# Fused attention, gated layer and expert routing on one core: where weight pieces land, how slot rows are stored, and added products on TensorE

## The chip, the cores and the metric

One NeuronCore of one Trainium2 chip runs the whole program. The metric is the time of one execution on the device in microseconds; the profile of one execution is shown beside the timed runs. Inputs lie in the chip's memory (HBM), the engines work on SBUF, and TensorE's sums are in PSUM, eight banks of 128 x 512 float32.

## The reference

Three layers, one after the other, in float32:

```python
# attention of B=8 batches, H=8 heads, S=512 rows, Ns=32 slots, DH=64
a  = softmax(scale * x @ state.T);   xread = a  @ state      # rows read the slots
a2 = softmax(scale * state @ x.T);   sread = a2 @ x          # slots read the rows
h  = concat([xread, sread], axis=2)                          # 8 * 544 = 4352 tokens of 512
# gated layer
xn = h / sqrt(mean(h*h) + 1e-6) * rms_g
h  = (silu(xn @ w_gate) * (xn @ w_val)) @ w_out              # 512 -> 1536 -> 512
# routed experts, E=8, only for tokens with h @ w_skip > 0
e  = argmax(h @ w_router);  out = h + p[e] * (relu(h @ w1[e]) @ w2[e])
```

## The kernel before, in words

**Tiles.** A tile is one batch's 512 attention rows; tiles 0 to 7 (`t < B`) are followed by a ninth (`t == B`) with the 256 slot rows of all batches. Then come the expert tiles. Each tile of the gated layer has 12 blocks `f` of 128 hidden columns. `up(t, 0, f)` makes the gate product in bank `ps_g`, `up(t, 1, f)` the value product in `ps_v`, `down(t, f)` adds to the four banks `ps_o`. Each float32 product is done in three passes on a high and a low part (lines 440 to 442 and 461 to 463), so weights, `x` and hidden values all exist as a high part (a ScalarE copy) and a low part (a VectorE subtraction).

**Order.** Every engine runs a list written out by hand: between `up` and `down` of tile `t` stand 20 numbered slots, in which the attention of tile `t+1` goes on (`SEG_AT`: st, nat, a2t, a1t, srp, xr, for head group 0 and then 1). Slots 1, 3, 5, ... stand after a gate product, slots 0, 2, 4, ... after a `down`. Engines meet at semaphores only, and each takes its list in order, so a late instruction holds everything listed after it on its engine.

**First chain.** For tile 0 nothing can be overlapped. TensorE does, in this order and for both head groups: st (scores, after the columns of x have landed), nat (transposes), a1t (transposes of the softmax), xr (the read rows), a2t; then `turn_in` (16 transposes of the normalised rows); then `front(0)`: up(0,0,0), srp of group 0, up(0,1,0), srp of group 1, up(0,0,1). On the way VectorE does the softmax's sums (lines 891 to 917), `weight_low` of pieces 0 to 2, the squares (line 926) and `normalise` (line 939); POOL does one power (line 1363); ScalarE copies PSUM (line 682). `up(0,1,0)` also waits for the low parts of pieces 0 to 7 (`w_lo`), which VectorE makes at line 981.

**Weights.** The gated layer's weights come as 36 pieces of 128 x 512 (256 KB) in a fixed order `blocks`: 12 at the beginning (0 to 11), the rest in the slots of tile 0, `blocks_in(s)`: two in each of slots 0 to 4, then a `w_out` piece in every odd slot from 5 and two others in slots 6, 8 and 10. Each piece lands raw (`staged`), ScalarE copies its high part (`weight_high`, line 719), VectorE subtracts (`weight_low`, line 981). Pieces 0 to 11 land in nine places of `wrb`; from piece 12 on they land in three places of `y`, two pieces are asked for in advance, and the load of a piece waits until the piece three before it is split. In slot s, ScalarE and VectorE do the attention step, then the pieces of the slot, and only then `hidden(t, f)`, which TensorE's next value product needs (line 998 frees `ps_v`).

**SyncE** issues nearly all transfers, in one list: the columns and rows of tile 0, pieces 0 to 11, the attention inputs of tile 1 (`load_att(1)`, after srp of group 1), pieces 12 and 13, four stores of split `w_out` weights (`store_split`), `store_slots(0)`, and then the slots. `store_slots` issues eight stores of 8 KB for each batch, one for each head. In tile 7 one transfer (line 1525) brings all slot rows back. The router rows (2 MB, the same for all partitions) go to `wrb` in slot 3 of tile 0; the first reader is `logit` of tile 0's rows, in tile 1's slots.

Of the kernel before, what the change touches and what calls it, by code (L numbers as in the profile page):

```python
# [13 lines left out]
P = 128  # L14
# [11 lines left out]
def build(nc, x_rows, x_cols, state, state_cols, w_gate, w_val, w_out, rms_g, w_skip, w_router, w1, w2, router_rows, out):  # L26
# [41 lines left out]
    wo_split = nc.dram_tensor("wo_split", [F, 2 * D], F32, kind="Internal").ap()  # L68
    slot_rows = nc.dram_tensor("slot_rows", [B * NS, D], F32, kind="Internal").ap()

    top = ExitStack()
    with top:
# [224 lines left out]
        def blocks_for(which, f):  # L297
# [3 lines left out]
            return [w is w_ and (k, fb) == (KD - 1, f // FB) for w, _, k, fb in blocks].index(True) + 1  # L301

        def staged(b):

            if b < N_FIRST - KD:
                return wrb[:, b % (1 + E), :], w_ld0[b % (1 + E)], (b // (1 + E) + 1) * 16
            i = b - (N_FIRST - KD)
            return y[:, i % NW, 0:BANK], w_ld[i % NW], (i // NW + 1) * 16

# [12 lines left out]
        def split_into(b):  # L322
# [3 lines left out]
            return [a[:, k, f * BANK:(f + 1) * BANK] for a in s]  # L326

        def blocks_in(s):
            return range(split_by[s - 1] if s else N_FIRST - KD, split_by[s])

        def blocks_ahead(s):
            return range(min(split_by[s - 1] if s else N_FIRST - KD, len(blocks) - 2) + 2,
                         min(split_by[s] + 2, len(blocks)))

        SEG_AT = [(0, "st"), (0, "nat"), (0, "a2t"), None, (0, "a1t"), (0, "srp"), (0, "xr"),
                  (1, "st"), (1, "nat"), (1, "a2t"), None, (1, "a1t"), (1, "srp"), (1, "xr")]
        SLOTS = 20
        N_FIRST = 4 * KD
        SLOT_OF_SQ, SLOT_OF_NORM = len(SEG_AT), len(SEG_AT) + 1
# [13 lines left out]
        def pe_program(pe):  # L353
# [138 lines left out]
            def front(t):  # L492
# [10 lines left out]
                up(t, 0, 1)  # L503

            pe.wait_ge(pool_set, N_SET)
            for seg in ("st", "nat", "a1t"):
                for g in range(G):
                    att(0, g, seg, together=True)
            for seg in ("xr", "a2t"):
                for g in range(G):  # L510
                    att(0, g, seg, together=True)
            pe.wait_ge(const_ld, 3 * 16)
            for k in range(KD):
# [140 lines left out]
        def act_program(act):  # L654
            def att(n, g, seg, together=False):
# [12 lines left out]
                elif seg == "a2t":  # L668
                    act.wait_ge(att_pe[g], at_pe(n, "a2t"))
                    act.activation(a2, ps_c[:, :], ACT.Copy).then_inc(att_act[g], 1)  # L670
                elif seg == "srp":
                    act.wait_ge(att_dve[g], at_dve(n, "r2"))
                    act.wait_ge(att_pe[g], at_pe(n, "srp"))
                    if n:
                        act.wait_ge(slot_st[g], n * HG * 16)
                    act.activation(srs[g][:, :], ps_c[:, 0:DH], ACT.Copy, scale=st_2[:, 3:4]).then_inc(att_act[g], 1)
                elif seg == "xr":
                    for q, ps in enumerate((ps_b, ps_a)):
                        act.wait_ge(att_pe[g], at_pe(n, f"xr{q}"))
                        if g == 0 and q == 0 and n:  # L680
                            act.wait_ge(xt_ps, k_at(n - 1, KD - 1))
                        act.activation(xn[:, :, g * GW + q * P:g * GW + (q + 1) * P],
                                       ps[:, :].rearrange("p (c k) -> p c k", c=CH), ACT.Copy).then_inc(att_act[g], 1)

            def squares(n):
# [3 lines left out]
                else:  # L689
                    act.wait_ge(slot8_ld, 16)  # L690
                for c in range(chunks_of(n)) if n else [2]:
# [648 lines left out]
        def pool_program(pool):  # L1340
# [43 lines left out]
            def set_late():  # L1384
                for g in range(G):
                    pool.wait_ge(slot_st[g], B * HG * 16)
                    pool.wait_ge(att_pe[g], B * len(ATT_PE))
# [63 lines left out]
        def sp_program(sp):  # L1451
# [25 lines left out]
            def load_block(b):  # L1477
                w, s, k, f = blocks[b]
                raw_w, landed, _ = staged(b)
                if b >= N_FIRST - KD + NW:  # L1480
                    sp.wait_ge(w_lo, b - NW + 1)
                elif 1 + E <= b < N_FIRST - KD:
                    sp.wait_ge(w_lo, b - E)
                sp.dma_start(raw_w, w[k * P:(k + 1) * P, f * BANK:(f + 1) * BANK]).then_inc(landed, 16)

            def store_slots(n):
                for g in range(G):
                    sp.wait_ge(att_act[g], at_act(n, "sr"))
                    for j in range(HG):
                        sp.dma_start(slot_rows[n * NS:(n + 1) * NS, (g * HG + j) * DH:(g * HG + j + 1) * DH],  # L1490
                                     srs[g][j * NS:(j + 1) * NS, :]).then_inc(slot_st[g], 16)

# [19 lines left out]
            def slot(t, s):  # L1512
# [8 lines left out]
                elif t == B - 1 and s == 1:  # L1521
                    for g in range(G):
                        sp.wait_ge(slot_st[g], B * HG * 16)
                    sp.wait_ge(xt_ps, k_at(t, KD - 1))
                    sp.dma_start(xn[:, 0:CS, :],
                                 slot_rows.rearrange("(c p) d -> p c d", p=P)).then_inc(slot8_ld, 16)
                if t == 0:
# [3 lines left out]
                    for b in blocks_ahead(s):  # L1531
                        load_block(b)
                    if s == 3:
                        load_router_rows()
# [25 lines left out]
            load_att(1)  # L1560
            for b in range(N_FIRST - KD, N_FIRST - KD + 2):
                load_block(b)
# [103 lines left out]
```

## Time and profile before

| what | value |
|---|---|
| timed runs | 1284.6, 1289.98, 1291.83 us; median 1289.98 |
| the profiled execution | 1285.54 us, of which 1283.7 us are the span of its instructions |
| TensorE busy | 1249.1 us, 97% of the span |
| VectorE, ScalarE, POOL busy | 685.1 (53%), 450.3 (35%), 87.8 us (7%) |
| chain that ended last | 91% TensorE, 3% VectorE, 2% SyncE's queue, 2% DMA |
| identity matrix written by POOL (line 1370) | ends at 1.67 us |
| all 13 set-up steps of POOL | end at 4.05 us |

### The profile page before, as it was taken

Reading aid. Unit: us, or ns where it says so; the run is one execution under the profiler, and the core shown is the slowest. Engines: PE = TensorE matmul, PEld = TensorE weight load, DVE = VectorE, ACT = ScalarE, POOL = GpSimd, SP = SyncE. Lnnn points to the kernel's source line nnn. Section 1 sums busy time; section 2 is a strip of 40 time slices with the busy share of each in tenths; the row PEclk is TensorE's granted clock in tenths of the full one; section 3 lists DMA queues with packets and bytes.
Section 4 is the critical chain, followed back from the end, with each engine's and each line's share of the span. In section 5 each row is a group of like instructions: output and inputs, shape, how many; then the busy total and the mean of one; then the engine's idle time right before and its main releaser. Section 6 shows DMA issues by size and latency. Waiting matters only on the chain.

```text
span 1283.7 us, 19966 instructions
## 1 busy us (share of the span) xinstructions
PE 1249.1 (97%) x6592; PEld 1018.3 (79%) x6593; DVE 685.1 (53%) x1552; ACT 450.3 (35%) x728; POOL 87.8 (7%) x113
## 2 busy tenths in 40 slices
PE   4989999999999999999999999999999999999997
PEld 3768877887887787788788778888898778888885
DVE  4554477357637645753763674475436633553533
ACT  3554333343333334333342433212314322342322
POOL 1000000100100010010001001001010011111111
PEclk7999999999999999999999999999999999999999
DMA  5554512431432152142135113222562642552521
GB/s 168 170 193 160 188 51 64 123 99 50 140 113 66 51 170 83 64 157 99 51 87 170 62 50 101 102 63 66 197 197 68 219 181 67 182 168 91 196 69 35
DMA packets 72440, 148.54 MB, mean 116 GB/s; under 512 B 19087, under 2 KB 27279, under 8 KB 72240
## 3 DMA queue, kind: packets, MB, share of 16 engines
q1 hardware_dynamic: 62704, 124.58, 30.1%
q0 software_dynamic: 6640, 17.49, 4.0%
q10 hardware_dynamic: 3024, 5.53, 1.4%
q8 instruction: 43, 0.70, 0.2%
q14 instruction: 29, 0.24, 0.1%
HBM read 117.77 MB, written 34.13 MB: 118 GB/s over the span
## 4 chain that ended last, share of the span: by engine, by line
PE 91%; DVE 3%; SPq 2%; DMA 2%; ACT 1%; issue 1%; DVEq 0%; POOL 0%; ACTq 0%; POOLq 0%
PE ps_v L440 7%; PE ps_g L440 7%; PE ps_v L442 7%; PE ps_v L441 7%; PE ps_g L442 7%; PE ps_o L461 7%; PE ps_o L462 7%; PE ps_o L463 7%; PE ps_g L441 7%; PE ps_o L611 3%; PE ps_o L613 3%; PE ps_o L612 3%; PE ps_g L589 2%; PE ps_g L590 2%; PE ps_g L591 2%; PE ps_v L591 2%
## 5 line engine op out<-in xcount | busy, mean ns | idle before, releaser
L992 DVE TENSOR_TENSOR hraw<-ps_g,hraw 128x512 f32<-128x512 f32 (+1 forms) x108 | 71.4, 661 | 192.4 <-ACT hraw L733 192.4
L440 PE MATMUL ps_v<-weights_sb 128*128 128x512 f32 (+1 forms) x432 | 169.0, 391 | 3.6 <-DVE hraw L998 3.6
L440 PE MATMUL ps_g<-weights_sb 128*128 128x512 f32 (+1 forms) x432 | 169.3, 392 | 1.2 <-DVE hraw L992 1.2
L741 ACT ACTIVATE h_hi<-hraw 128x512 fp32r<-128x512 f32 (+1 forms) x108 | 65.7, 608 | 287.1 <-DVE hraw L998 269.5
L442 PE MATMUL ps_v<-weights_sb 128*128 128x512 f32 (+1 forms) x432 | 164.0, 380 | 0.0
L442 PE MATMUL ps_g<-weights_sb 128*128 128x512 f32 (+1 forms) x432 | 163.9, 379 | 0.0
L441 PE MATMUL ps_v<-weights_sb 128*128 128x512 f32 (+1 forms) x432 | 163.8, 379 | 0.0
L441 PE MATMUL ps_g<-weights_sb 128*128 128x512 f32 (+1 forms) x432 | 163.7, 379 | 0.0
L1015 DVE SCALAR_TENSOR_TENSOR product<-y,wrb 128x512 f32<-128x512 f32 x252 | 160.3, 686 | 0.0
L461 PE MATMUL ps_o<-weights_sb,h_hi 128*128 128x512 f32 x408 | 160.3, 393 | 0.0
L463 PE MATMUL ps_o<-weights_sb,h_lo 128*128 128x512 f32 x408 | 158.9, 389 | 0.0
L462 PE MATMUL ps_o<-weights_sb,h_hi 128*128 128x512 f32 x408 | 158.9, 389 | 0.0
L733 ACT ACTIVATE hraw<-ps_g 128x512 f32<-128x512 f32 (+1 forms) x108 | 62.0, 574 | 205.3 <-PE ps_g L442 204.5
L1000 DVE TENSOR_TENSOR h_lo<-hraw,h_hi 128x512 fp32r<-128x512 f32 (+1 forms) x108 | 71.9, 665 | 79.8 <-ACT h_hi L741 79.8
L998 DVE TENSOR_TENSOR hraw<-ps_v,hraw 128x512 f32<-128x512 f32 (+1 forms) x108 | 71.2, 659 | 74.5 <-PE ps_v L442 74.3
L440 PEld LDWEIGHTS ps_v<-weights_sb 128*128 128x128 f32 x432 | 81.7, 189 | 25.4 <-issue 5.9
L440 PEld LDWEIGHTS ps_g<-weights_sb 128*128 128x128 f32 x432 | 81.6, 189 | 23.0 <-issue 5.9
L442 PEld LDWEIGHTS ps_v<-weights_sb 128*128 128x128 f32 x432 | 81.6, 189 | 16.0
L442 PEld LDWEIGHTS ps_g<-weights_sb 128*128 128x128 f32 x432 | 81.5, 189 | 16.0
L441 PEld LDWEIGHTS ps_v<-weights_sb 128*128 128x128 f32 x432 | 81.9, 189 | 13.9
L441 PEld LDWEIGHTS ps_g<-weights_sb 128*128 128x128 f32 x432 | 81.7, 189 | 13.9
L463 PEld LDWEIGHTS ps_o<-weights_sb,h_lo 128*128 128x128 f32 x408 | 76.6, 188 | 16.0
(256 smaller groups left out, 1934.4 us busy)
## 6 DMA issues: line engine op xcount, KB each, us to landing
weights_sb<-wo_split SPq DMA_DIRECT2D x96, 512.0 KB, 3.6
wrb<-in_w SPq DMA_DIRECT2D x24, 512.0 KB, 6.3
xt_in<-in_x_cols SPq DMA_DIRECT2D x16, 512.0 KB, 4.1
xa<-in_x_rows SPq DMA_DIRECT2D x16, 512.0 KB, 4.6
out<-y SPq DMA_DIRECT2D x8, 1024.0 KB, 6.0
wo_split<-weights_sb SPq DMA_DIRECT2D x12, 512.0 KB, 3.2
xres<-sorted_rows POOLq DMA_DIRECT2D x21, 257.0 KB, 3.0
xr<-sorted_rows ACTq DMA_DIRECT2D x21, 257.0 KB, 2.9
```

What stands on the lines that cost most here:

```text
L440: pe.matmul(ps[:, 0:w], whi, xhi, start=(k == 0), stop=False)
L441: pe.matmul(ps[:, 0:w], whi, xlo, start=False, stop=False)
L442: last = pe.matmul(ps[:, 0:w], wlo, xhi, start=False, stop=(k == KD - 1))
L461: pe.matmul(ps_o[c][:, :], hhi, whi, start=(f == 0), stop=False)
L462: pe.matmul(ps_o[c][:, :], hhi, wlo, start=False, stop=False)
L463: last = pe.matmul(ps_o[c][:, :], hlo, whi, start=False, stop=(f == FC - 1))
L733: act.activation(hraw[:, 0:w], ps_g[:, 0:w], ACT.Sigmoid).then_inc(sig, 1)
L741: act.activation(h_part(h_s[0], t, f), hraw[:, 0:w], ACT.Copy).then_inc(h_hi_done, 1)
L992: dve.tensor_tensor(hraw[:, 0:w], ps_g[:, 0:w], hraw[:, 0:w], ALU.mult).then_inc(gmul, 1)
L998: dve.tensor_tensor(hraw[:, 0:w], ps_v[:, 0:w], hraw[:, 0:w], ALU.mult).then_inc(hmul, 1)
L1000: dve.tensor_tensor(h_part(h_s[1], t, f), hraw[:, 0:w], h_part(h_s[0], t, f), ALU.subtract).then_inc(h_lo_done, 1)
L1015: dve.scalar_tensor_tensor(out=product[:, n % 2, :], in0=y[:, c, 0:D], scalar=1.0, in1=wrb[:, e, :], op0=ALU.mult, op1=ALU.mult, accum_out ...
```

## The change

Pieces that aren't late (`soon`: all but the `w_out` pieces from the fifth on) now land in the nine places of `wrb`, six in advance; the eight late ones use the three places of `y`, two in advance. The router rows follow in slot 12, when `wrb` has been read. The slot rows of a group are stored in one transfer, in another layout, and come back in eight transfers. TensorE gets 44 products `ones` x `identity` (`keep_busy`, 128 columns each) whose result in `ps_g` is overwritten unread, and in the first chain it waits for steps of other engines between them; st, nat and a1t are written out. These are the hunks, all but three that only change the count of a wait:

```diff
@@ -66,7 +66,7 @@
     sorted_rows = nc.dram_tensor("sorted_rows", [E * CAP, ROW], F32, kind="Internal").ap()
     wo_split = nc.dram_tensor("wo_split", [F, 2 * D], F32, kind="Internal").ap()
-    slot_rows = nc.dram_tensor("slot_rows", [B * NS, D], F32, kind="Internal").ap()
+    slot_rows = nc.dram_tensor("slot_rows", [B, G, HG, NS, DH], F32, kind="Internal").ap()
     top = ExitStack()
     with top:
@@ -300,12 +300,22 @@
             w_ = (w_gate, w_val)[which]
             return [w is w_ and (k, fb) == (KD - 1, f // FB) for w, _, k, fb in blocks].index(True) + 1
+        late = [b for b, (w, _, k, _) in enumerate(blocks) if w is w_out and k >= NWO]
+        soon = [b for b in range(len(blocks)) if b not in late]
         def staged(b):
-
-            if b < N_FIRST - KD:
-                return wrb[:, b % (1 + E), :], w_ld0[b % (1 + E)], (b // (1 + E) + 1) * 16
-            i = b - (N_FIRST - KD)
-            return y[:, i % NW, 0:BANK], w_ld[i % NW], (i // NW + 1) * 16
+            if b in late:
+                i = late.index(b)
+                return y[:, i % NW, 0:BANK], w_ld[i % NW], (i // NW + 1) * 16
+            i = soon.index(b)
+            return wrb[:, i % (1 + E), :], w_ld0[i % (1 + E)], (i // (1 + E) + 1) * 16
+        def place_free(b):
+            order, places = (late, NW) if b in late else (soon, 1 + E)
+            i = order.index(b) - places
+            return order[i] + 1 if i >= 0 else 0
         def rank_bank(t):
             return ps_a if t < B else ps_o[0][:, S // 2:S]
@@ -325,17 +335,23 @@
                 return [a[k % NWO] for a in s]
             return [a[:, k, f * BANK:(f + 1) * BANK] for a in s]
+        N_FIRST = 4 * KD
         def blocks_in(s):
             return range(split_by[s - 1] if s else N_FIRST - KD, split_by[s])
+        SLOT_OF_ROUTER = 12
+        LOADS_AHEAD, LATE_AHEAD = 6, 2
+        load_after = {b: min([i for i, n in enumerate(split_by) if b < n + (LATE_AHEAD if b in late else LOADS_AHEAD)])
+                      for b in range(N_FIRST - KD + LOADS_AHEAD, len(blocks))}
         def blocks_ahead(s):
-            return range(min(split_by[s - 1] if s else N_FIRST - KD, len(blocks) - 2) + 2,
-                         min(split_by[s] + 2, len(blocks)))
+            return [b for b, after in load_after.items() if after == s]
         SEG_AT = [(0, "st"), (0, "nat"), (0, "a2t"), None, (0, "a1t"), (0, "srp"), (0, "xr"),
                   (1, "st"), (1, "nat"), (1, "a2t"), None, (1, "a1t"), (1, "srp"), (1, "xr")]
         SLOTS = 20
-        N_FIRST = 4 * KD
         SLOT_OF_SQ, SLOT_OF_NORM = len(SEG_AT), len(SEG_AT) + 1
         SLOT_OF_PICK, SLOT_OF_EXP, SLOT_OF_RANK = 12, 13, 14
         LOGITS_IN_SLOT = (3, 2, 2, 4, 3, 4, 4, 3, 2, 2, 4, 3)
@@ -502,13 +518,37 @@
                     logits(t - 1)
                 up(t, 0, 1)
+            def keep_busy(n):
+                for _ in range(n):
+                    pe.matmul(ps_g[:, 0:P], ones[:, :], ident[:, :], start=True, stop=True)
+            pe.wait_ge(pool_set, 3)
+            keep_busy(9)
             pe.wait_ge(pool_set, N_SET)
-            for seg in ("st", "nat", "a1t"):
-                for g in range(G):
-                    att(0, g, seg, together=True)
+            att(0, 0, "st", together=True)
+            keep_busy(3)
+            att(0, 1, "st", together=True)
+            for g in range(G):
+                att(0, g, "nat", together=True)
+            keep_busy(6)
+            pe.wait_ge(att_dve[1], at_dve(0, "m1"))
+            keep_busy(4)
+            pe.wait_ge(att_act[0], at_act(0, "e1"))
+            keep_busy(4)
+            pe.wait_ge(att_dve[0], at_dve(0, "s1"))
+            keep_busy(3)
+            att(0, 0, "a1t", together=True)
+            keep_busy(2)
+            att(0, 1, "a1t", together=True)
             for seg in ("xr", "a2t"):
                 for g in range(G):
                     att(0, g, seg, together=True)
+            keep_busy(5)
+            pe.wait_ge(att_sq_dve, 2)
+            keep_busy(4)
+            pe.wait_ge(att_ms, 1)
+            keep_busy(4)
             pe.wait_ge(const_ld, 3 * 16)
             for k in range(KD):
                 turn_in(0, k)
@@ -1477,18 +1517,14 @@
             def load_block(b):
                 w, s, k, f = blocks[b]
                 raw_w, landed, _ = staged(b)
-                if b >= N_FIRST - KD + NW:
-                    sp.wait_ge(w_lo, b - NW + 1)
-                elif 1 + E <= b < N_FIRST - KD:
-                    sp.wait_ge(w_lo, b - E)
+                if place_free(b):
+                    sp.wait_ge(w_lo, place_free(b))
                 sp.dma_start(raw_w, w[k * P:(k + 1) * P, f * BANK:(f + 1) * BANK]).then_inc(landed, 16)
             def store_slots(n):
                 for g in range(G):
                     sp.wait_ge(att_act[g], at_act(n, "sr"))
-                    for j in range(HG):
-                        sp.dma_start(slot_rows[n * NS:(n + 1) * NS, (g * HG + j) * DH:(g * HG + j + 1) * DH],
-                                     srs[g][j * NS:(j + 1) * NS, :]).then_inc(slot_st[g], 16)
+                    sp.dma_start(slot_rows[n, g].rearrange("j s d -> (j s) d"), srs[g][:, :]).then_inc(slot_st[g], 16)
             def load_router_rows():
                 sp.dma_start(wrb[:, 0, :], w_skip.unsqueeze(0).broadcast_to([P, D])).then_inc(wrb_ld, 16)
@@ -1520,17 +1556,20 @@
                     store_slots(t + 1)
                 elif t == B - 1 and s == 1:
                     for g in range(G):
-                        sp.wait_ge(slot_st[g], B * HG * 16)
+                        sp.wait_ge(slot_st[g], B * 16)
                     sp.wait_ge(xt_ps, k_at(t, KD - 1))
-                    sp.dma_start(xn[:, 0:CS, :],
-                                 slot_rows.rearrange("(c p) d -> p c d", p=P)).then_inc(slot8_ld, 16)
+                    for b in range(B):
+                        c, q = divmod(b * NS, P)
+                        sp.dma_start(xn[q:q + NS, c, :].rearrange("s (g j d) -> s g j d", g=G, d=DH),
+                                     slot_rows[b].rearrange("g j s d -> s g j d")).then_inc(slot8_ld, 16)
                 if t == 0:
                     for b in blocks_in(s):
                         if blocks[b][0] is w_out:
                             store_split(b)
                     for b in blocks_ahead(s):
                         load_block(b)
-                    if s == 3:
+                    if s == SLOT_OF_ROUTER:
+                        sp.wait_ge(w_lo, soon[-1] + 1)
                         load_router_rows()
             def load_unit(u, e):
@@ -1558,7 +1597,7 @@
             for b in range(KD, N_FIRST - KD):
                 load_block(b)
             load_att(1)
-            for b in range(N_FIRST - KD, N_FIRST - KD + 2):
+            for b in range(N_FIRST - KD, N_FIRST - KD + LOADS_AHEAD):
                 load_block(b)
             for b in range(2 * KD, N_FIRST - KD):
                 store_split(b)
```

## Rows read from the trace of the kernel before

**Rows 1.** Stretches: busy time of the engines, granted clock, DMA share, GB/s.
```profile
core 0: us, PE busy (x) PEld busy (x) DVE busy (x) ACT busy (x) POOL busy (x), PEclk, DMA share, GB/s
20.00:30.00 10.00, 6.35 (x45) 5.55 (x44) 5.70 (x15) 4.38 (x9) 1.05 (x1) 0.67 0.26 84
...
150.00:825.00 675.00, 675.00 (x3600) 543.04 (x3599) 388.77 (x977) 247.09 (x399) 33.10 (x33) 1.00 0.30 94
```
**Rows 2.** Waits of TensorE, 0 to 165 us: total, times, longest.
```profile
PE ps_a L367 <- DMA xt_in<-in_x_cols: 6.4, 1, 6.4
PE ps_b L383 <- DVE xat L913: 5.2, 1, 5.2
...
PE ps_v L440 <- DVE hraw L998: 3.1, 1, 3.1
...
PE ps_a L367 <- ACT xn L682: 0.6, 1, 0.6
```
**Rows 3.** Timeline of TensorE, 0 to 45 us: start, duration, instructions, idle before.
```profile
9.03 1.93 PE L367 MATMUL ps_o<-xt_in,sdt 64*32 64x512 f32 x8 [0.74 <-DMA xt_in<-in_x_cols]
10.89 1.11 PE L373 MATMUL ps_b<-ident,soft 128*128 128x128 f32 x4
...
19.75 1.12 PE L383 MATMUL ps_o<-ident,xat 128*128 128x128 f32 x4 [0.95 <-DVE xat L913]
...
22.66 1.92 PE L401 MATMUL ps_o<-sd,sc 64*128 64x128 f32 x16
...
29.81 1.57 PE L425 MATMUL ps_a<-ident,xn 128*128 128x128 f32 x4 [3.65 <-DVE xn L939]
...
38.21 0.50 PE L440 MATMUL ps_v<-weights_sb 128*128 128x512 f32 x1
```
**Rows 4.** Timelines of VectorE and ScalarE, 0 to 60 us.
```profile
12.04 0.69 DVE L897 TENSOR_REDUCE st_m<-ps_b 128x16 f32<-128x512 f32 x1 [2.19 <-PE ps_b L373]
...
35.37 4.90 DVE L981 TENSOR_TENSOR weights_sb<-wrb,weights_sb 128x512 fp32r<-128x512 f32 x8
...
24.61 1.08 ACT L682 ACTIVATE xn<-ps_o 128x512 f32<-128x512 f32 x2 [0.62 <-PE ps_o L401]
```
**Rows 5.** Timeline of TensorE, 58 to 165 us: the same forms at full clock.
```profile
59.94 0.60 PE L378 MATMUL ps_a<-ident,soft 128*128 128x128 f32 x4
...
88.15 1.06 PE L367 MATMUL ps_a<-xt_in,sdt 64*32 64x512 f32 x8 [0.59 <-ACT xn L682]
```
**Rows 6.** Line 401, 80 to 90 us: ns minimum/median/maximum, first and last start.
```profile
L401 PE MATMUL ps_b<-sd,soft x8: 272/272/373, 83.5 to 84.3; 64*128 64x128 f32 x8
```
**Rows 7.** Short stretches, columns as in rows 1.
```profile
25.00:26.00 1.00, 1.00 (x7) 0.92 (x6) 0.19 (x1) 0.90 (x3) 0.00 (x0) 0.65 0.58 184
...
66.85:70.00 3.15, 3.15 (x8) 2.50 (x8) 2.38 (x7) 3.13 (x5) 0.00 (x0) 0.50 0.43 152
...
1270.00:1272.00 2.00, 1.96 (x8) 1.63 (x9) 0.00 (x0) 0.00 (x0) 0.00 (x0) 0.89 0.10 33
```
**Rows 8.** Timelines of ScalarE, VectorE and SyncE around 64 us.
```profile
62.03 0.63 ACT L667 ACTIVATE xat<-xat 128x512 f32<-128x512 f32 x1 [0.78 <-DVE xat L899]
64.17 1.30 ACT L719 ACTIVATE weights_sb<-y 128x512 fp32r<-128x512 f32 x2 [1.50 <-DMA y<-in_w_gate]
...
66.11 0.68 DVE L998 TENSOR_TENSOR hraw<-ps_v,hraw 128x512 f32<-128x512 f32 x1
...
55.50 5.92 SPq L1490 DMA_DIRECT2D slot_rows<-sr  x8
61.46 0.90 SPq L1484 DMA_DIRECT2D y<-in_w_gate  x2
```
**Rows 9.** Slot rows and router rows: issues, readers, time to landing.
```profile
L1525 SPq DMA_DIRECT2D xn<-slot_rows x1: 371/371/371, 825.1 to 825.1; - x1
...
L695 ACT ACTIVATE soft<-xn x2: 616/616/617, 880.4 to 881.0; 128x512 f32<-128x512 f32 x2
...
wrb<-in_router_rows SPq DMA_DIRECT2D x1, 2048.0 KB, 10.3
...
L1015 DVE SCALAR_TENSOR_TENSOR product<-y,wrb x252: 678/686/693, 168.1 to 870.7; 128x512 f32<-128x512 f32 x126
```

More of the change, by code:

```diff
@@ L674, in att @@
                     if n:
-                        act.wait_ge(slot_st[g], n * HG * 16)
+                        act.wait_ge(slot_st[g], n * 16)
                     act.activation(srs[g][:, :], ps_c[:, 0:DH], ACT.Copy, scale=st_2[:, 3:4]).then_inc(att_act[g], 1)
@@ L689, in squares @@
                 else:
-                    act.wait_ge(slot8_ld, 16)
+                    act.wait_ge(slot8_ld, B * 16)
                 for c in range(chunks_of(n)) if n else [2]:
@@ L1385, in set_late @@
                 for g in range(G):
-                    pool.wait_ge(slot_st[g], B * HG * 16)
+                    pool.wait_ge(slot_st[g], B * 16)
                     pool.wait_ge(att_pe[g], B * len(ATT_PE))
```

## The prediction, made before the changed kernel was run

> **What bounds the kernel.** I read the stretches first. From 150 to 825 us TensorE is busy in all 675 of 675 us at full clock [rows 1], while VectorE is busy 389 us and ScalarE 247 us. Nothing the change does to transfers or stores can be felt there, unless it makes TensorE wait. What can be gained lies where TensorE waits or runs at half clock, and that is at the beginning: between 20 and 30 us it is busy 6.35 of 10 us at a mean clock of 0.67 [rows 1]. The waits say for what [rows 2]: 6.4 us for the first columns of x, 5.2 us for VectorE's softmax sums, one wait of 3.1 us for line 998, and one of 0.6 us for a copy of the read rows. The timelines give the rest: 3.65 us before `turn_in` [rows 3], and the same forms taking about twice as long in the first chain as later (1.93 against 1.06 us for the eight of line 367, 1.1 against 0.60 us for four transposes [rows 3, 5]).
>
> The change has three parts. I cost the added products first, then the weight pieces, then the rest.
>
> **Added products: price and cover.** The trace has none of this form (128 rows and 128 columns in plain float32). Nearest is line 401, 64 rows by 128 columns, in pairs that run beside one another. At low clock 16 records, which are four pairs, take 1.92 us [rows 3], so 0.43 us for one product with the tail left out; at full clock eight records of one half, four products, start within 0.8 us [rows 6], so 0.21 us. I take 0.21 and 0.43. The 44 products are then 9.4 to 19 us of TensorE, and they are free only inside its waits.
> - Nine run from 1.7 us: 9 x 0.43 = 3.9 us, done by 5.6, before the columns land at 6.4 [rows 2].
> - Three stand between the two groups' st. The first st ends at 8.3 at low clock; three more end at 9.6 where st of group 1 could start at 9.03 [rows 3]. That is 0.6 us late at low clock, nothing at full clock (7.4 + 0.6 = 8.0).
> - 17 stand before a1t of group 0, in a wait of 5.2 us [rows 2]. They fit at full clock (3.6 us) and not at low clock (7.3 us, 2.1 late). The point from which they hold the chain is 5.2 / 17 = 0.30 us each. Behind a1t stand xr, VectorE's copies and everything else of tile 0.
> - Two before a1t of group 1 hide behind VectorE's sums for that group (2 us).
> - 13 stand before `turn_in`, 3.65 us at low clock in the wait now [rows 3]. At full clock they take 2.8 us and the waits between them are for steps that end 1.2 and 2.0 us before the normalised rows, so they fit; at low clock about 1.3 us are late.
>
> **What a full clock in the first chain gives.** When does the clock rise? TensorE was continuously busy from 20.8 us and rose at 25.7 (0.65 as the mean of 25 to 26 [rows 7]); after the restart at 66.85 it was low for 3.15 us [rows 7]. With work from 1.7 us on, almost without a pause, I expect it up between 5 and 10 us and kept up.
> - To the first maxima (line 897, 12.04 us [rows 4]): st 1.93 to 1.06 is 0.9, the transposes 1.11 to 0.60 is 0.5, together 1.4 us if it is up by 9 us, -0.6 if not. Taken: 1.0.
> - From the end of the softmax (19.7) to the last copy of the read rows (24.61 + 1.08 = 25.7) [rows 3, 4]: 6.0 us now. At full clock a1t takes 0.6, VectorE's two copies end 1.35 after the start, xr of group 0 ends at 1.75, and ScalarE's four copies of 0.55 end at 3.95. Gain 2.0 us; ScalarE, not TensorE, is then the bound.
> - From `normalise` to `up(0,1,0)` at 38.2 us [rows 3]: the first `turn_in` paces with `normalise` and stays; the low parts of x end at 34.8 instead of 35.4, and the value product waits for four low parts of pieces 4 to 7 at 4.90 / 8 = 0.61 us each [rows 4]: 34.8 + 2.45 = 37.3. TensorE itself would be there at 36.1. Gain 0.9 us, not the 2.2 that TensorE alone would give.
>
> Sum of the first chain: 1.0 + 2.0 + 0.9 = 3.9 us, at best 4.3, at worst (low clock throughout) a loss of 0.6 + 2.1 + 1.3 = 4.0 us.
>
> **Weight pieces six in advance.** The 3.1 us wait of `up(0,1,3)` [rows 2] is for line 998 at 66.11, which stands on VectorE behind the low parts of pieces 14 and 15, and those behind ScalarE's line 719 at 64.17, which waited 1.50 us for the transfer [rows 8]. The transfer was issued at 61.46 because four `store_split` and the eight stores of `store_slots` (5.92 us from 55.50) stood ahead of it on SyncE's queue, and landed 2.7 us after its issue [rows 8]. Now pieces 14 to 17 are issued right behind 12 and 13, ahead of those stores, so before 55.5 us, and have over 7 us to land. What is late next is ScalarE: the exponential ends at 62.03 + 0.63, so line 719 starts at 62.6 instead of 64.17 and the wait shrinks by 1.6 us, to 1.5. Pieces 12 and 13 keep their place behind `load_att(1)`, so no more than that. After the wait eight matmuls ran at 0.50 clock for 3.15 us [rows 7], 1.6 us more than at full clock. Does a pause of 1.5 us still drop the clock? A pause of 0.6 did not [rows 5], one of 2.2 us before 1270 did (0.89 as the mean of 1270 to 1272 [rows 7]). Bounds 0 and 1.6; I take 1.0. The 0.6 us wait at 88 us [rows 2, 5] stands behind a `w_out` piece queued after the 2 MB of router rows (10.3 us to land [rows 9]); moving those rows takes it away. Sum 1.6 + 1.0 + 0.6 = 3.2 us, between 1.6 and 3.8.
>
> **The rest costs nothing.** Router rows in slot 12, near 112 us, land at 122 to 125 and are first read at 168.1 [rows 9]; without that cover each us late would be a us on VectorE. The eight smaller stores become two, on a queue for which TensorE never waits after 89 us. The reload of slot rows is now eight transfers of 256-byte pieces; even at 1.2 us of issue and 4 us of landing each one after the other they are in 40 us, against 825.1 to 880.4 us [rows 9], and the `w_out` loads behind them are asked for four blocks ahead. A late piece still has its three places and the same advance.
>
> **Sum.** 3.9 + 3.2 = 7.1 us. The profiled execution took 1285.54 us, so it would become 1278.4; the median of the runs is 1289.98, 4.4 us above it, and gives 1282.9, say 1283. The three runs spread over 7 us, so 0.5% (6.4 us) is about what can be told from no change.
>
> **Rivals.**
> 1. *The transposes let the clock fall again.* Between the last added product and `up(0,0,0)` stand only waits and 16 transposes. In the trace of before they ran without a pause from 29.8 us at low clock, and it rose only among the products after them. Five low products cost 1.0 us more, of which the wait for pieces 4 to 7 hides all; slow transposes cost up to the 0.9 us of the third term. Then 1284. Against it: the pause ahead of them is now 1 us instead of 3.65 [rows 3]. The Trainium skill, "TensorE: Matmul & The Clock Gate", Part 4: PE-mode transpose, says that work in transpose mode isn't counted as busy for the clock; by that rule this rival is the case.
> 2. *The pieces land no earlier where it counts.* Two more megabytes of attention inputs and pieces 12 to 17 share the engines, and 14 and 15 come in after 64 us, or ScalarE is late for another cause. Then only the chain's 3.9 us remain: 1286. For it: the DMA engines are nearly full around 55 us. Against it: the margin of 7 us against 2.7.
> 3. *The added products hold the chain.* The clock stays low until after a1t: a loss of 4.0 against a gain of 3.2 gives 1291, no change. Against it: busy stretches of 5 us raised the clock [rows 7].
> 4. *Slower.* The same place with a dearer product: if one takes 0.85 us at low clock (two records for each that I count), nine end at 9.4 instead of 6.4, 17 take 14.5 us in the place of 5.2, 13 take 11 in the place of 3.65. The chain loses some 20 us: 1307. It decides from 0.42 us each at low clock, where loss and gain are even. Against it: line 401's records, and a clock that would have risen by then.
>
> **Chances and range.** Forecast 0.60 (own range 1278 to 1287: terms 6 to 8 us, and the scatter of a median), rival 1 0.10, rival 2 0.13, rival 3 0.11, rival 4 0.06. Leaving out rival 4, most of rival 3 and the ends: 1276.5 to 1289. Faster by over 0.5% needs less than 1283.5: most of the forecast's lower part and a good half of its middle with the scatter, a little of rivals 1 and 2: 0.55; within 0.5% 0.39; slower 0.06.
>
> **What the profile after would show.** The eight of line 367 for group 1 in 1.06 us, line 897 near 11.0 us, four transposes of a1t in 0.6 us, the last copy of line 682 near 22.7, `up(0,1,0)` near 34.3 waiting for VectorE's line 981, PEclk 1.00 from 12 to 36 us, records of the added products 0.11 us apart. Line 998 of block 2 still with a wait of TensorE before it, of about 1.5 us, and no wait of ScalarE for pieces 14 and 15. No wait at line 367 near 80 us, and 675 of 675 us busy in the middle. Wrong would be: added products running past the step that they wait beside, a clock of 0.50 after 12 us, or a new wait for a transfer between 40 and 120 us.

## The result and the profile after

Six runs of the changed kernel have a median of 1278.34 us (1274.94 to 1280.57), six of the kernel before on the same chip 1288.3 us (1284.6 to 1291.83). The ratio is 0.9923, 95% interval 0.9903 to 0.9942: 10 us less. The profiled execution took 1274.94 us with a span of 1273.3, 10.3 us less than before. Line numbers have moved: 440 is now 456, 998 is 1038, 897 is 937, 719 is 759, 401 is 417; SyncE's pieces, 1484, are 1522, its slot rows 1527 (from 1490), `store_split` 1537 (from 1501) and the reload 1563 (from 1525); line 524 is the added product.

Stretches of the profile after (columns as in rows 1), beside [rows 1]:

```profile
26.00:30.00 4.00, 2.98 (x18) 2.19 (x19) 3.31 (x7) 2.09 (x4) 0.00 (x0) 1.00 0.00 0
...
150.00:815.00 665.00, 665.00 (x3555) 534.69 (x3555) 385.20 (x971) 243.50 (x392) 33.12 (x33) 1.00 0.30 92
```

The middle is what it was: busy without a pause, so nothing of the gain is there. The waits of TensorE up to 160 us, beside [rows 2]:

```profile
PE ps_a L383 <- DMA xt_in<-in_x_cols: 0.8, 1, 0.8
PE ps_o L383 <- DMA xt_in<-in_x_cols: 0.8, 1, 0.8
...
PE ps_v L456 <- DVE hraw L1038: 0.8, 1, 0.8
PE ps_v L456 <- DVE weights_sb L1021: 0.7, 1, 0.7
```

The 6.4 us wait has become 0.8 us behind the added products, which is cover and no gain; the 3.1 us wait is 0.8; the one for the read rows is gone; and `up(0,1,0)` has a new one of 0.7 us for line 1021, VectorE's low parts of pieces 4 to 7. Timeline of TensorE, the same view as [rows 3]:

```profile
1.73 3.75 PE L524 MATMUL ps_g<-ident,ones 128*128 128x128 f32 x18 [1.73 <-POOL ident L1410]
6.28 1.06 PE L383 MATMUL ps_a<-xt_in,sdt 64*32 64x512 f32 x8 [0.80 <-DMA xt_in<-in_x_cols]
...
9.00 1.06 PE L383 MATMUL ps_o<-xt_in,sdt 64*32 64x512 f32 x8 [0.80 <-DMA xt_in<-in_x_cols]
...
13.54 2.72 PE L524 MATMUL ps_g<-ident,ones 128*128 128x128 f32 x22 [0.76 <-DVE st_m L937]
16.33 0.66 PE L399 MATMUL ps_b<-ident,xat 128*128 128x128 f32 x4
...
18.40 0.66 PE L399 MATMUL ps_o<-ident,xat 128*128 128x128 f32 x4 [0.96 <-DVE xat L953]
...
20.01 1.09 PE L417 MATMUL ps_o<-sd,sc 64*128 64x128 f32 x16
...
26.39 1.42 PE L441 MATMUL ps_a<-ident,xn 128*128 128x128 f32 x4 [0.58 <-DVE xn L979]
...
33.90 0.50 PE L456 MATMUL ps_v<-weights_sb 128*128 128x512 f32 x1 [0.68 <-DVE weights_sb L1021]
...
59.73 0.50 PE L456 MATMUL ps_v<-weights_sb 128*128 128x512 f32 x1 [0.75 <-DVE hraw L1038]
```

Nine added products are 18 records: 0.42 us each, all but the last two at low clock. Eleven are 22 records in 2.72 us: 0.25 each at full clock with the tail. They end at 16.26, and a1t starts at 16.33, so hardly anything of that wait is left. The eight of line 383 take 1.06 us from the first on. VectorE, ScalarE and SyncE beside [rows 4, 8]:

```profile
10.69 0.69 DVE L937 TENSOR_REDUCE st_m<-ps_b 128x16 f32<-128x512 f32 x1 [1.79 <-PE ps_b L389]
...
21.18 1.09 ACT L722 ACTIVATE xn<-ps_o 128x512 f32<-128x512 f32 x2
...
51.31 1.29 ACT L759 ACTIVATE weights_sb<-wrb 128x512 fp32r<-128x512 f32 x2 [1.69 <-DMA wrb<-in_w_gate]
...
57.13 1.14 ACT L759 ACTIVATE weights_sb<-wrb 128x512 fp32r<-128x512 f32 x2
...
46.26 1.93 SPq L1522 DMA_DIRECT2D wrb<-in_w_gate  x4
...
49.40 2.37 SPq L1537 DMA_DIRECT2D wo_split<-weights_sb  x4
51.82 1.34 SPq L1527 DMA_DIRECT2D slot_rows<-sr  x2
```

Pieces 12 to 15 are issued at 46.26 in a row, ahead of the stores. ScalarE has no wait for pieces 14 and 15 at 57.13; for 12 and 13 it waits 1.69 us at 51.31 (2.79 before).

**Where the 10 us are.** Three places in all kernels of this study are easy to find: the start of srp of group 1 (end of the first chain), tile 1's first product, and the end of the span. All numbers are from one profiled execution each; the timed medians stand beside the median of the kernel before in the same series.

| kernel | srp of group 1 | from there to tile 1 | tile 1 to end | median | before, same series | ratio, 95% interval |
|---|---|---|---|---|---|---|
| before | 41.17 | 110.62 | 1131.9 | | | |
| changed | 36.84 | 105.72 | 1130.7 | 1278.3 | 1288.3 | 0.9923, 0.9903 to 0.9942 |
| no_fillers | 41.95 | 107.13 | 1130.2 | 1281.6 | 1286.7 | 0.9951, 0.9933 to 0.9969 |
| fillers_only | 37.93 | 111.42 | 1129.3 | 1283.8 | 1286.7 | 0.9970, 0.9956 to 0.9984 |
| advance_two | 38.37 | 110.65 | 1130.6 | 1281.2 | 1286.7 | 0.9949, 0.9929 to 0.9969 |
| eight_stores | 38.38 | 106.49 | 1130.9 | 1277.0 | 1286.7 | 0.9917, 0.9896 to 0.9938 |
| fillers_doubled | 39.01 | 107.98 | 1134.1 | 1281.4 | 1286.9 | 0.9957, 0.9944 to 0.9970 |
| without_first12 | 38.38 | 107.19 | 1131.1 | 1277.5 | 1286.9 | 0.9932, 0.9917 to 0.9946 |
| without_middle19 | 38.91 | 106.06 | 1131.1 | 1278.5 | 1286.9 | 0.9944, 0.9929 to 0.9959 |
| without_last13 | 38.73 | 106.23 | 1131.1 | 1277.0 | 1286.9 | 0.9927, 0.9912 to 0.9942 |
| after_again | 37.68 | 106.59 | 1130.8 | 1276.3 | 1287.2 | 0.9912, 0.9895 to 0.9928 |
| pieces_before_attention | 37.42 | 104.68 | 1132.1 | 1274.7 | 1287.2 | 0.9898, 0.9881 to 0.9915 |
| pieces_before_and_tail | 36.74 | 104.68 | 1131.6 | 1275.1 | 1287.2 | 0.9912, 0.9895 to 0.9930 |
| pieces_before_41 | 36.89 | 104.67 | 1130.8 | 1275.0 | 1287.9 | 0.9902, 0.9879 to 0.9925 |

From before to changed, the first chain gives 4.3 us, the rest of tile 0 4.9 us, and all that follows 1.2 us. The last is no part of the change: that stretch varies from 1129.3 to 1134.1 us among kernels that are the same there but for one pause near the end. Two executions of the same code, changed and after_again, differ by 0.8 and 0.9 us in the first two columns, so a difference of that size between two rows needs a second sign.

### The profile page after: what moved, and what is told of

Read it like the earlier page. It is cut to its first block, busy times and chain, and to the rows that moved or that the text cites. A ratio compares the mean times of both kernels' runs of the same rounds, so it can differ in the third digit from the quotient of the medians.

```text
span 1273.3 us, 20101 instructions
## 1 busy us (share of the span) xinstructions
PE 1251.8 (98%) x6680; PEld 1023.8 (80%) x6681; DVE 685.1 (54%) x1552; ACT 449.8 (35%) x728; POOL 87.3 (7%) x113
## 4 chain that ended last, share of the span: by engine, by line
PE 93%; DVE 2%; DMA 1%; ACT 1%; SPq 1%; issue 1%; POOL 0%; ACTq 0%; DVEq 0%; POOLq 0%
PE ps_v L456 8%; PE ps_g L456 7%; PE ps_v L458 7%; PE ps_v L457 7%; PE ps_o L477 7%; PE ps_o L478 7%; PE ps_o L479 7%; PE ps_g L458 7%; PE ps_g L457 7%; PE ps_o L651 4%; PE ps_o L653 3%; PE ps_o L652 3%; PE ps_g L629 2%; PE ps_g L630 2%; PE ps_g L631 2%; PE ps_v L631 2%
```

## The experiments

The theory was that the gain is two separate sums: full clock in the first chain, and pieces 14 and 15 out from behind the stores. The rivals were that one gain runs into the next wait, or that only one of the parts works.

**One part alone.** `no_fillers` goes back to the old order of the first chain:

```diff
-            pe.wait_ge(pool_set, 3)
-            keep_busy(9)
...
+            for seg in ("st", "nat", "a1t"):
+                for g in range(G):
+                    att(0, g, seg, together=True)
```

> The changed kernel without the 44 added products and the waits between them; pieces, stores and router rows as changed. Theory (the gain is two separate sums, 4.3 us from the clock of the first chain and 4.9 us from the pieces): up(0,1,0) starts at 38.2 us as before, the wait of up(0,1,3) is near 1 us, tile 1's first product starts 4.9 us earlier than before (146.9), and the time is 5 us below before. Rival (the pieces only look quicker since the chain ahead of them is shorter): tile 1 starts at 150 or later and the time is within 2 us of before.

Measured 5.1 us below before. `up(0,1,3)` still waits, 1.4 us, now without a low clock behind it; the rest of tile 0 is 3.5 us shorter, where 4.9 was expected. The pieces work without the products.

`fillers_only` puts that code into the kernel before and nothing else:

> The kernel before with the 44 added products and the waits between them and nothing else of the change. Theory: up(0,1,0) starts near 33.9 us, the wait of 3.1 us at up(0,1,3) stays with eight low-clock matmuls behind it, tile 1 starts 4.3 us earlier than before (147.5) and the time is 4 to 5 us below before. Rival (a shorter first chain runs into the same transfer, so the wait grows by what was gained): tile 1 starts near 151 and the time is that of before.

Measured 2.9 us below before by medians, 3.9 by the ratio. The chain ends 3.2 us earlier (41.17 to 37.93), but the rest of tile 0 becomes 0.8 us longer: `up(0,0,3)` waits 1.2 us, `up(0,1,3)` 2.8 us behind ScalarE's wait of 3.84 us for piece 12, and the clock is low behind the second (its products take 0.63 us in place of 0.39). So the rival has a small share: about a quarter of the chain's gain was lost at the transfer. By medians the two parts alone sum to 8.0 us, by ratios to 10.2; both together gave 10 to 11, and with intervals of 2 us each that is no proof of more than a sum. Up to tile 1 the traces give 2.7 and 2.4 us for the parts alone and 6.9, 7.5 and 9.2 us for eight_stores, after_again and changed. Part of that gap is no doing of the edits: the columns of group 1 landed at 9.67 and 10.03 us in the two, at 8.99 in the kernel before.

**The advance.** `advance_two` changes one number:

```diff
-        LOADS_AHEAD, LATE_AHEAD = 6, 2
+        LOADS_AHEAD, LATE_AHEAD = 2, 2
```

> The changed kernel with two pieces in advance in place of six, in the same nine places. Theory (the advance counts, since pieces 14 and 15 are otherwise queued behind the stores of split weights and slot rows): ScalarE waits for piece 14 again, but less than before since store_slots is two transfers; up(0,1,3) waits about 2 us with or without low clock behind it, tile 1 starts at 144 to 146, time 2 to 4 us above the changed kernel (1280 to 1282). Rival (the nine places alone count): tile 1 at 142.6 and the time of the changed kernel.

All that the pieces had given is gone (110.65 us against 110.62 before), though nine places are there. The time is the one expected, but tile 1 starts at 149.0 us, not between 144 and 146. `up(0,1,3)` waits 2.17 us, and a microsecond later the clock falls. ScalarE's timeline of that kernel:

```profile
55.35 1.26 ACT L759 ACTIVATE weights_sb<-wrb 128x512 fp32r<-128x512 f32 x2 [4.20 <-DMA wrb<-in_w_gate]
...
61.88 1.27 ACT L759 ACTIVATE weights_sb<-wrb 128x512 fp32r<-128x512 f32 x2 [0.64 <-DMA wrb<-in_w_gate]
```

The longer wait is for piece 12, whose place in the queue is the same. It was issued at 47.94 and copied at 55.35, 7.4 us; in `fillers_only`, also with two in advance, 7.2 us; with six in advance 5.1, 5.6, 5.8 and 3.8 us (changed, eight_stores, after_again, no_fillers). With two in advance the four 512 KB stores come one microsecond behind it, with six three. That they share the engines with the reads ahead of them would explain it, but the kernel before had 5.4 us with two in advance, so this stays open.

**The stores of slot rows.**

```diff
-                    sp.dma_start(slot_rows[n, g].rearrange("j s d -> (j s) d"), srs[g][:, :]).then_inc(slot_st[g], 16)
+                    for j in range(HG):
+                        sp.dma_start(slot_rows[n, g, j], srs[g][j * NS:(j + 1) * NS, :]).then_inc(slot_st[g], 16)
```

> The changed kernel with eight stores of 8 KB for each batch's slot rows in place of two, in the new layout. Theory (they stand behind pieces 12 to 17 now and nobody waits for that queue): tile 1 starts within 0.2 us of 142.6, the time within 1 us of the changed kernel's 1278. Rival (the shorter queue is what lets the pieces come in time): a wait of ScalarE for pieces 18 and later and 1 to 3 us more.

1277.0 against 1278.3 and 1276.3 for the changed kernel: this part is worth nothing. Tile 1 starts at 144.9 us and not within 0.2 of 142.6, but after_again, without this edit, has 144.3. The reload in eight transfers doesn't cost either: issued within 3.8 us at 815.9, read at 871.1.

**Which added products pay.** Four kernels change their number: `keep_busy` calls are doubled but for the first, or left out for a group.

> The changed kernel with twice the added products everywhere but in the first nine (79 in all). Theory (a product costs 0.21 us at full clock and the waits are nearly used up): the 34 ahead of a1t of group 0 end 2.5 us late and the 26 ahead of turn_in 1.5 us late; srp of group 1 starts 2.5 to 3.5 us later than in the changed kernel and the time is 2 to 4 us above it. Rival (waiting TensorE has room to spare): within 0.5 us of the changed kernel.

4.5 us above the changed kernel, counted from before in each series (5.5 against 10 us gained). By tile 1 this profile is 4.4 us behind the changed kernel's, and 2.1 and 2.7 behind those of eight_stores and after_again. TensorE:

```profile
11.19 7.76 PE L524 MATMUL ps_g<-ident,ones 128*128 128x128 f32 x68
18.78 0.60 PE L399 MATMUL ps_b<-ident,xat 128*128 128x128 f32 x4
...
23.56 5.97 PE L524 MATMUL ps_g<-ident,ones 128*128 128x128 f32 x52
29.36 0.60 PE L441 MATMUL ps_a<-ident,xn 128*128 128x128 f32 x4
```

Not one wait is left between them. 34 products take 7.6 us, 0.22 each, and a1t starts 2.5 us later than in the changed kernel (18.78 against 16.33); `turn_in` starts at 29.36 against 26.39. srp of group 1 is 2.2 us later, a little less than expected. The full-clock price was right, and the waits are nearly used up in the changed kernel.

> The changed kernel without the first twelve added products (nine ahead of st, three between the two st). Theory: st and nat of both groups run at low clock, line 937 starts 1.4 us later, the clock is up near 12 us and the products behind it keep it up; srp of group 1 1.4 us later, time 1 to 2 us above the changed kernel. Rival (the first twelve are what brings the clock up for the whole chain): low clock until after xr, 3.5 us later or more.

> The changed kernel without the 19 added products between nat and a1t of group 1. Theory: the pause before a1t drops the clock near 15 us as in the kernel before, a1t and xr run at low clock, the last thirteen added products run at low clock too and some end late; srp of group 1 2 to 3.5 us later, time 2 to 4 us above the changed kernel. Rival (the first twelve have done it): no change.

> The changed kernel without the last thirteen added products, between a2t and turn_in. Theory: the pause of 3.8 us drops the clock, transposes and first products run at low clock, but VectorE's low parts of pieces 4 to 7 bound up(0,1,0), so no more than 0.9 us later. Rival (VectorE isn't the bound here): 2 us or more later; second rival (the earlier products keep the clock up over the pause): no change and PEclk 1.00 throughout.

None is far from the changed kernel: 9.4, 8.4 and 9.9 us below before, against 10 and 10.9. Only the middle group is clear at a glance. Its TensorE timeline shows low clock for a1t and xr (1.09 and 1.92 us in the place of 0.66 and 1.09):

```profile
16.40 1.09 PE L399 MATMUL ps_b<-ident,xat 128*128 128x128 f32 x4 [4.98 <-DVE st_t L938]
...
21.29 1.92 PE L417 MATMUL ps_o<-sd,sc 64*128 64x128 f32 x16
```

The chain then ends 2.1 us later, and its median is 1.6 to 2.5 us worse. What the first twelve bring depends on the execution. In `eight_stores`, with the same first chain as the changed kernel:

```profile
1.72 4.21 PE L524 MATMUL ps_g<-ident,ones 128*128 128x128 f32 x18 [1.72 <-POOL ident L1410]
6.70 1.93 PE L383 MATMUL ps_a<-xt_in,sdt 64*32 64x512 f32 x8 [0.77 <-DMA xt_in<-in_x_cols]
8.57 1.65 PE L524 MATMUL ps_g<-ident,ones 128*128 128x128 f32 x6
10.14 1.41 PE L383 MATMUL ps_o<-xt_in,sdt 64*32 64x512 f32 x8
```

Here the clock was still low at 6.7 us. The columns of group 1, issued at 4.33, landed 5.4 us later, at 9.7, and the three products between the two st made the second start at 10.14, 0.4 us after them; in `advance_two` they landed at 9.1 and it started at 10.05.

The first chain can be read in three parts, and then the profiles agree closely. The first part ends when the columns of group 1 land: 8.9 to 10.0 us, whatever the kernel. The second ends with the start of VectorE's first maxima (line 937 of the changed kernel). It takes 1.73 us in all eight profiles in which the clock was up by 7.4 us, 3.05, 3.06 and 3.05 in before, `no_fillers` and `without_first12`, and 2.3 to 3.0 in the three in which the clock rose only near 11 us. The third, to srp of group 1, takes 29.1 and 29.2 us in before and `no_fillers`, 26.2 in the nine profiles with all later products, 26.6 in `without_last13`, 28.2 in `without_middle19`, 28.4 in `fillers_doubled`. So the first twelve are worth 1.3 us where the clock rises in time and nothing to speak of where it doesn't (3.03 in `advance_two`, whose columns landed as early as those of `without_first12`); the middle ones are worth 2 us, the last thirteen 0.4. The 0.84 us between changed and after_again are the landing of the columns.

`without_last13` tests the pause before `turn_in`. Its stretches and TensorE's timeline:

```profile
28.00:29.00 1.00, 0.99 (x4) 0.39 (x3) 1.00 (x4) 0.00 (x0) 0.00 (x0) 0.53 0.00 0
...
31.00:32.00 1.00, 1.00 (x7) 0.96 (x6) 0.90 (x3) 0.83 (x3) 0.00 (x0) 0.77 0.00 0
```

```profile
27.88 1.57 PE L441 MATMUL ps_a<-ident,xn 128*128 128x128 f32 x4 [4.27 <-DVE xn L976]
29.24 1.06 PE L441 MATMUL ps_b<-ident,xn 128*128 128x128 f32 x4
30.10 1.71 PE L441 MATMUL ps_o<-ident,xn 128*128 128x128 f32 x8
31.56 0.48 PE L456 MATMUL ps_g<-weights_sb 128*128 128x512 f32 x1
```

The pause of 4.27 us dropped the clock, all 16 transposes ran at 0.50, and yet `up(0,1,0)` comes only 0.4 us later than in `eight_stores` or `advance_two` (35.78 against 35.40 and 35.38): VectorE is the bound, as forecast, and 0.9 was the upper end.

**A better version.** What was left of the wait at `up(0,1,3)` was ScalarE waiting for piece 12, queued behind the attention inputs, though its place was free. The pieces were put first:

```diff
-            load_att(1)
             for b in range(N_FIRST - KD, N_FIRST - KD + LOADS_AHEAD):
                 load_block(b)
+            load_att(1)
```

> The changed kernel once more, beside the next three on one chip. Both theories: within 1 us of 1278, up(0,1,3) with a wait of 0.8 to 1.5 us ahead of it.

> The changed kernel with the six pieces 12 to 17 issued ahead of load_att(1) instead of behind it, their places being free by then. Theory (what is left of the wait at up(0,1,3) is ScalarE waiting for piece 12, queued behind the attention inputs): no wait of ScalarE for a piece in slot 0, no wait at up(0,1,3), tile 1's first product 0.8 to 1.5 us earlier, time 1 us lower. Rival (the attention inputs are then late, since 1.5 MB stand ahead of them on SyncE's queue): a wait of TensorE for xt_in near 46 us and a time the same or higher.

ScalarE, in the slots where it had waited:

```profile
50.11 1.15 ACT L759 ACTIVATE weights_sb<-wrb 128x512 fp32r<-128x512 f32 x2
...
55.78 1.14 ACT L759 ACTIVATE weights_sb<-wrb 128x512 fp32r<-128x512 f32 x2
```

No wait is left, neither here nor at `up(0,1,3)`, and none for tile 1's `xt_in`. The rest of tile 0 takes 104.68 us in place of 106.59 in after_again and 105.72 in the changed kernel's first profile, 1.9 and 1.0 us less, and the median is 1.6 us below the changed kernel's in the same series. The intervals of the two ratios overlap; the waits that are gone, and the next two kernels with the same 104.7 us, are what makes it clear. (after_again itself, at 1276.3, came out a little below the 1277 to 1279 expected of it.)

> The last kernel with eight more added products ahead of the very last second_products, where TensorE waits 2.2 us for line 1304. Theory (that pause drops the clock in most executions, 3.4 us at half clock and so 1.7 us): PEclk 1.00 to the end of the products, 1 to 1.7 us less than the kernel without them. Rival (the drop near the end is past the last products, or the eight run beyond the pause): no change, or 0.3 us more.

The edit is one more `keep_busy(8)` ahead of the last `second_products`. No gain by the median (1275.07 against 1274.74). Without it, the pause of 2.22 us let the clock fall behind it in the profiled execution. The stretch after it in `pieces_before_attention`:

```profile
1262.00:1265.00 3.00, 3.00 (x9) 2.35 (x8) 0.00 (x0) 0.00 (x0) 0.59 (x1) 0.58 0.23 33
```

With the added products the clock stays up; their row in TensorE's timeline of `pieces_before_and_tail`:

```profile
1259.17 2.04 PE L524 MATMUL ps_g<-ident,ones 128*128 128x128 f32 x16 [0.95 <-issue]
```

But of the thirteen profiles with this pause of 2.2 to 2.5 us, the clock fell during the last products in three only (before, fillers_doubled, pieces_before_attention), so there is little to save on average; my "in most executions" was wrong.

> The version with pieces 12 to 17 ahead of load_att(1), and without the three added products between the two st (41 in all). Theory (where the clock is still low at 6.6 us these three end 1 us after the columns of group 1 have landed, and where it has risen they aren't needed): st of group 1 always starts when its columns land, between 9.0 and 9.6 us; the clock stays up or comes up no later; the slow half of the executions gains about 1 us, the median 0 to 1 us below 1274.7. Rival (the three are what lets the clock rise by 9 us or keeps it up): low clock until 12 us or later in all executions, 1 us more.

Second st at 9.02 as its columns land, low clock gone before it, chain at 36.89. The median, 12.9 us below before, is not to be told from the version with 44 (12.5). Whether the slow half gains was not to be seen in one profile.

## Why the prediction was right, and where its sizes were off

1. *The bound and the place.* Right: busy 665 of 665 us in the middle, all of the gain that can be placed lies before 90 us.
2. *Price of an added product.* 0.43 and 0.21 us taken; 0.22 measured in long rows at full clock, and 4.21 us for nine at low clock in `eight_stores`, 0.43 each with start and tail left out. (44 products at 0.21 are 9.2 us, not 9.4, and thirteen at 0.43 would end 1.9 us late, not 1.3, so the worst case was a loss of 4.6 us.) The nine are hidden, the 17 fit at full clock with nothing to spare (the last ends at 16.26, a1t starts at 16.33), the 13 fit, and the doubled count overruns by about what 0.22 us each says.
3. *First chain, 3.9 us.* 4.3 us. Terms: 1.0 taken for line 897, 1.35 measured (12.04 to 10.69); 2.0 for the stretch to the last copy, 2.07 measured (25.69 to 22.27, less 1.35); 0.9 for the rest, 0.9 measured (38.21 to 33.90 is 4.31, less 3.42). VectorE's low parts of pieces 4 to 7 did become the bound. The 1.0 was a middle between 1.4 and -0.6. The changed kernel's profile had the upper end; `eight_stores` and `advance_two`, in which the clock was up too late, had -0.1, so the lower end was too low and the 1.0 is a mean of two cases that no execution shows.
4. *Pieces in advance, 3.2 us.* 4.9 us, and this is the mis-sized term. By TensorE's marks: `up(0,1,3)` starts 7.12 us earlier, 2.8 more than the chain gave, where the forecast had 1.6; the full clock behind it gave 1.5 (taken 1.0, bound 1.6); the read rows' wait 0.65 (0.6). The failed sentence is "Pieces 12 and 13 keep their place behind `load_att(1)`, so no more than that": in this execution ScalarE's wait for piece 12 shrank from 2.79 to 1.69 us too. In after_again and eight_stores that wait was 2.55 and 2.49 us and `up(0,1,3)` waited 1.38 and 1.42, which is the 1.5 forecast. So part of the excess belongs to the one profile: in those two the rest of tile 0 gave 4.0 and 4.1 us, just above the upper bound of 3.8.
5. *Does a pause of 1.5 us drop the clock?* No at 1.38 to 1.42 us, in five of these kernels; 2.17 us in `advance_two` and 2.80 in `fillers_only` did, near the end 2.2 us did in three profiles and not in the others.
6. *Nothing for router rows and stores.* Right for the stores, by `eight_stores`. The router rows weren't tried alone: they lie in the places of `wrb` that the pieces now use. They were issued at 101.96, some 10 us earlier than forecast, and read from 158.8.
7. *Sum.* 7.1 us forecast, 10.0 timed, 9.2 by tile 1 of the profiled execution. 0.4 is the chain, 1.7 the pieces, 1.2 the stretch behind, which the change doesn't touch. The time itself came out 4.7 us below the 1283 forecast, at the lower edge of the forecast's own range of 1278 to 1287: 2.9 us are gain, and 1.7 are the start of the sum, a median of three runs at 1289.98 where six gave 1288.3. after_again, the same code, had 1276.3, just below even the wider range from 1276.5, so that the first series stayed inside is in part luck.
8. *Rivals.* Rival 1 fell: PEclk is 1.00 from 26 to 30 us, where TensorE does little but transposes. In `without_last13`, where the clock was low at their start, it rose at 31.5, before the first product at 31.56, with nothing but transposes since 27.88. The Trainium skill, "TensorE: Matmul & The Clock Gate", Part 4: PE-mode transpose, has it that a transpose doesn't count as busy in the same way; here the measurement decides: the clock rose with nothing but float32 transposes running. It doesn't always: in the kernel before, transposes ran from 29.81 to 33.6 us and the clock came back only at the end of this stretch, among the products behind them:

```profile
35.00:36.00 1.00, 1.00 (x4) 0.78 (x3) 1.00 (x3) 1.00 (x3) 0.00 (x0) 0.53 0.00 0
```

   Rival 2 fell, and `advance_two` shows what it would have looked like. Rival 3's 0.30 us a product as the point of decision is borne out from the other side, by the doubled count at full clock. Rival 4 fell with the price.

## What to carry to other kernels

In a chain of short steps, unread products in TensorE's waits can bring the clock up for the steps between them: here 2.9 us of the chain surely, and 1.3 more where the clock rises in time. Each batch must end before its wait does, at the clock that it really gets: twice the number cost 2.2 us at full clock, and three at low clock held the second st back by 0.4 to 0.9 us. In this chain the ones in the longest pause, ahead of the most work, paid most (2 us). A transfer that others wait for should be queued ahead of stores and ahead of a wait for another engine as soon as its place is free. Here the deeper advance gave 3.5 to 4.9 us by the trace, and moving two lines of a queue 1.0 to 1.9 us more. Judge such changes by marks in several traces, set against the landing that each chain starts from, since two executions of one kernel differ by more than the edit.

## What the runs showed that was not expected

The clock can fall while TensorE is shown busy without a pause. In the profile after, 32 records of nine columns each (the logits) run from 905.6 to 909.1, and then the 256-column products take 0.41 us in place of 0.28. Timeline, and stretches:

```profile
905.61 1.85 PE L496 MATMUL ps_o<-wr,soft 128*128 128x9 f32 x16
907.32 1.93 PE L496 MATMUL ps_o<-wr,xat 128*128 128x9 f32 x16
```

```profile
908.00:909.00 1.00, 1.00 (x12) 1.00 (x11) 0.17 (x1) 0.00 (x0) 0.00 (x0) 1.00 0.10 39
...
910.00:911.00 1.00, 1.00 (x7) 1.00 (x6) 0.00 (x0) 0.00 (x0) 0.00 (x0) 0.50 0.27 82
```

In that stretch fifteen products start 0.21 us apart in place of 0.12, which costs 1.4 us. What the clock goes by there isn't shown. A low clock near this place (908 to 920 us) is in eleven of the fourteen profiles, longer in `fillers_doubled`, and not in before, `no_fillers` and `fillers_only`. With the pause near the end and the start of the first chain, these are three places where the same program comes out a microsecond or two apart, which is of the size of the scatter of the runs; that it is all of it was not shown.
